# Mask with heads innermost from one DRAM line, and part of the first routing inside the attention's last pair

## The chip, the cores and the metric

The kernel runs on one core of one Trainium2 chip. The metric is the device time of an execution in microseconds; lower is better. Each core has TensorE (PE) for matrix multiplication, VectorE (DVE) and ScalarE (ACT) for elementwise work, GpSimd (POOL), SyncE (SP) which here only issues transfers, and 16 DMA engines that all queues share.

## The reference

Three stages follow one another. All data are float32.

```python
# 1: decayed linear attention, batch 2, 8 heads, 768 positions, head size 64
intra = (q k^T) * Dmask        # Dmask[i, j] = lam ** (i - j) for i >= j, else 0
out   = intra v + (q * lam ** (i + 1)) kv_state
kv_state = lam_block * kv_state + (k * rev_pow)^T v
# 2: top-1 mixture of 8 experts on x = out, 1536 rows of 512
logits = (x / |x|) @ (emb / |emb|).T / tau
idx    = argmax(logits);  gate = softmax(logits)[idx]
out    = gate * (relu(x @ w1[idx]) @ w2[idx])
# 3: top-2 mixture with noisy gates, other weights
noisy  = x @ w_gate + log1p(exp(x @ w_noise)) * noise
out    = sum over the two best experts of weight * (relu(x @ w1[e]) @ w2[e])
```

## The kernel before

**Attention.** It works in 12 tiles of 128 positions (6 tiles for each of the two batches, alternating), taken two at a time: six pairs, index `m`. A tile `t` arrives as one load of 1 MB (`qkv`), with queries and keys transposed, and keys and values by row. For each tile TensorE computes scores (L635), VectorE multiplies them with the decay mask (`mask_scores`, L929, two operations per tile, 512 elements each, one for even and one for odd heads), TensorE makes the outputs (state part L648, masked part L655) and the update of the state (L671), VectorE advances the state (L938), scales the next queries (L915) and decays the next keys (L921). ScalarE copies the outputs (L491), TensorE turns them into rows (L681), ScalarE keeps them in `x_all` (L496) and sums their squares (L498). TensorE scores the experts for the pair (L693) and VectorE keeps those logits (`keep_logits`, L945).

**The mask.** VectorE builds in `powz` (each partition the same) for each head a line of 257 numbers: 128 zeros, then lam to the power 0, 1, 2 and so on (L897 to L904). Partition `j` of the mask needs that line beginning at another place. The kernel stores 35 copies of the lines to DRAM (`pow_d`, ScalarE's queue, L471) and reads them back with four transfers (`load_mask`, L218), two on SP's queue and two on ScalarE's, each for every fourth partition, 8 heads of 128 numbers each. `qpow` (L474) is a copy of the positive powers.

**Weights of the first expert.** They come in eight pieces of 128x1024. ScalarE rounds a piece (L509 or L514) and VectorE takes the rest (`split_first`, L960). `PIECES` names the pieces that are handled in each pair, `LATE` those behind it.

**First routing.** After the sixth pair TensorE turns the logits of all 12 tiles (L725), ScalarE takes the roots of the norms (L511), and VectorE scales the logits (L1072 to L1074), finds each row's maximum (`best`, L985, one MAX per tile) and its index (`best_at`, L990, one per tile), counts the rows of each expert with TensorE's help (`count`, L733 and L734) and inverts the placement (L744), which gives `source`, the rows of each expert tile (L1049). GpSimd then fetches the first rows (L370), once the sources are known and all stores of `x_d` (L290) have landed. `keep_warm` (L866) is three matmuls of zeros that fill the time.

**Experts.** The two mixtures run their tiles of 128 rows through L761 to L784, three matmuls for each product.

Each engine runs its own stream in the written order, and waits only on semaphores. The order of work is thus the order of the code. `step(ins)` makes VectorE wait for its own instruction.

Of the kernel before, what the change touches and what calls it, by code (L numbers as in the profile page):

```python
# [14 lines left out]
P = 128  # L15
# [3 lines left out]
def moe_pipeline(nc, q_in, lam, emb, tau, gates, noise, w1, w2, out):  # L19
# [16 lines left out]
    SHIFTS = 4  # L36
    COPIES = P // SHIFTS + SHIFTS - 1
# [4 lines left out]
    with ctx:  # L42
# [7 lines left out]
        pow_d = nc.dram_tensor("pow_d", (COPIES, H, ROW), F32, kind="Internal").ap()  # L50
# [80 lines left out]
        mask = sb("mask", [P, H, P], at=att)  # L131
# [33 lines left out]
        powz = over_w("powz", [P, H, ROW])  # L165
# [61 lines left out]
        PIECES = [(0,), (1,), (2,), (3,), (4,), (5,)]  # L227
        LATE = (6, 7)
# [31 lines left out]
        def _(sp):  # L260
# [10 lines left out]

            load_qkv(0, 0)
            sp.dma_start(emb_s[:, 0, :], emb).then_inc(emb_in, 16)
            sp.wait_ge(pow_made, 1)
            load_qkv(1, 1)
            sp.wait_ge(pow_stored, 16)
            for b in range(0, SHIFTS, 2):
                load_mask(sp, b)
# [190 lines left out]
        def _(act):  # L469
            act.wait_ge(pow_made, 1)  # L470
            act.dma_start(pow_d, powz[0:COPIES, :, :]).then_inc(pow_stored, 16)  # L471
            for hh in range(2):
                part = slice(hh * DH, (hh + 1) * DH)
                nc.scalar.copy(qpow[part, :, :], powz[part, hh::2, P + 1:2 * P + 1]).then_inc(qpow_made, 1)  # L474
            act.wait_ge(pow_stored, 16)
            for b in range(1, SHIFTS, 2):
                load_mask(act, b)
# [3 lines left out]
            nc.scalar.activation(emb_n[:, 1:2], emb_n[:, 0:1], ACT.Sqrt).then_inc(emb_root, 1)  # L481
            def take_emb():
# [16 lines left out]

            for m in range(TT // 2):  # L500
# [9 lines left out]
            act.wait_ge(x_sq, TT)  # L510
            nc.scalar.activation(norm[:, 0, :], ssq[:, :], ACT.Sqrt).then_inc(rooted, 1)  # L511
# [113 lines left out]
        def _(pe):  # L625
# [77 lines left out]

            for t in range(2):
                scores(t)
            for m in range(TT // 2):
# [5 lines left out]
                if more:  # L712
                    update(2 * m + 1)
                if m == 0:
# [8 lines left out]
            pe.wait_ge(lg_kept, TT // 2)  # L723
            for m in range(TT // 2):
                last = pe.transpose(upd_ps[:, m * 64:(m + 1) * 64], lgA[:, m, :], ident[0:64, 0:64])  # L725
            last.then_inc(lg_turned, 1)
# [161 lines left out]
        def _(dve):  # L888
# [8 lines left out]
            nc.vector.memset(powz[:, :, 0:P], 0.0)  # L897
            step(nc.vector.memset(powz[:, :, P:P + 1], 1.0))

            dve.wait_ge(lam_in, 16)  # L900
            step(nc.vector.tensor_copy(powz[:, :, P + 1:P + 2], lam_b[:, :].unsqueeze(2)))
            n = 1
            while n < P:
                ins = nc.vector.tensor_tensor(out=powz[:, :, P + n + 1:P + 2 * n + 1], in0=powz[:, :, P + 1:P + n + 1],  # L904
                                              in1=powz[:, :, P + n:P + n + 1].to_broadcast([P, H, n]), op=ALU.mult)
# [12 lines left out]
            def decay_k(t):  # L918
# [3 lines left out]
                                        in1=mask[:, :, P - 1:P].to_broadcast([P, H, DH]),  # L922
# [23 lines left out]

            dve.wait_ge(emb_root, 1)
# [328 lines left out]
```

## Time and profile before

| What | Value |
|---|---|
| Median of 3 timed runs | 710.5 us (710.28 to 711.16) |
| Profiled execution | 712.04 us |
| Its span | 710.3 us |
| TensorE matmul busy | 648.2 us, 91% |
| VectorE busy | 355.1 us, 50% |
| ScalarE busy | 288.7 us, 41% |
| GpSimd busy | 197.0 us, 28% |
| Mean granted TensorE clock | 0.967 of full |

The span is from the first to the last instruction of the profiled execution; the rest of its time lies around it. A line such as L929 is line 929 of the kernel. An engine's busy time is the time in which one of its instructions was at work. The granted clock is the share of TensorE's full clock, 1.00 or 0.50, that it had in a stretch.

### The profile page before, as it was taken

How to read it: one execution, taken by the hardware profiler on the slowest of the kernel's cores; microseconds unless marked ns; L12 is line 12 of the kernel's file. 1: busy time of each engine (PE TensorE's matmuls, PEld its weight loads, DVE VectorE, ACT ScalarE, POOL GpSimd, SP SyncE). 2: the span in 40 equal slices, each digit the busy share in tenths (PEclk: the TensorE clock that was granted, in tenths of full speed). 3: DMA queues.
4: the chain of work that ended last, by engine and by line, in shares of the span. 5: the costliest groups of instructions: out<-in, count | busy, mean ns of one | idle time of the engine just before them, and what ended most of it. 6: DMA issues, size and time to landing. Idle time of an engine off the chain costs nothing.

```text
span 710.3 us, 13608 instructions
## 1 busy us (share of the span) xinstructions
PE 648.2 (91%) x3733; PEld 532.3 (75%) x3734; DVE 355.1 (50%) x628; ACT 288.7 (41%) x430; POOL 197.0 (28%) x291
## 2 busy tenths in 40 slices
PE   2999389999999999962999999999999999999994
PEld 2888258888888888651688888888888888888883
DVE  3888566565565656138543626235245444512211
ACT  2345616464556446131533535244244444422220
POOL 2000011222122122100333444343443535343332
PEclk9999779999999999985999999999999999999998
DMA  6977759756665561462551636427236371212110
GB/s 193 366 274 259 266 169 389 258 174 204 215 226 197 196 235 35 143 203 90 150 201 66 209 116 211 155 79 232 89 118 214 117 245 59 71 59 60 45 59 19
DMA packets 40004, 118.45 MB, mean 167 GB/s; under 512 B 9533, under 2 KB 10557, under 8 KB 38413
## 3 DMA queue, kind: packets, MB, share of 16 engines
q1 hardware_dynamic: 27222, 89.51, 37.4%
q0 software_dynamic: 10608, 28.08, 11.8%
q10 hardware_dynamic: 2154, 0.60, 0.4%
q8 instruction: 12, 0.20, 0.1%
q14 instruction: 8, 0.07, 0.0%
HBM read 103.40 MB, written 18.43 MB: 172 GB/s over the span
## 4 chain that ended last, share of the span: by engine, by line
PE 86%; DVE 5%; DMA 3%; ACT 2%; issue 2%; POOL 0%; ACTq 0%; SPq 0%; POOLq 0%; DVEq 0%
PE bank L782 11%; PE bank L761 11%; PE bank L784 11%; PE bank L763 11%; PE bank L783 11%; PE bank L762 11%; PE bank L771 5%; PE bank L752 3%; PE bank L655 2%; PE bank L648 2%; PE bank L635 2%; PE bank L866 1%; PE bank L681 1%; DVE at_row L1045 1%; DMA x_all<-x_d 1%
## 5 line engine op out<-in xcount | busy, mean ns | idle before, releaser
L761 PE MATMUL bank<-W,xTh 128*128 (+1 forms) x360 | 148.9, 414 | 2.8 <-DVE xTl L1091 2.8
L782 PE MATMUL bank<-W,hTh 128*128 (+1 forms) x360 | 140.7, 391 | 1.8 <-DVE yrow L1107 0.8
L763 PE MATMUL bank<-W,xTl 128*128 (+1 forms) x360 | 141.0, 392 | 0.0
L762 PE MATMUL bank<-W,xTh 128*128 (+1 forms) x360 | 140.6, 390 | 0.0
L784 PE MATMUL bank<-W,hTl 128*128 (+1 forms) x360 | 140.4, 390 | 0.0
L783 PE MATMUL bank<-W,hTh 128*128 (+1 forms) x360 | 140.1, 389 | 0.0
L526 ACT ACTIVATE hrow<-bank 128x512 f32<-128x512 f32 x90 | 53.7, 597 | 148.1 <-PE bank L763 148.1
L530 ACT CAST hTh<-bank 128x512 fp32r<-128x512 f32 x90 | 52.8, 587 | 148.9 <-PE bank L771 148.8
L1097 DVE TENSOR_TENSOR hTl<-bank,hTh 128x512 fp32r<-128x512 f32 x90 | 62.1, 690 | 94.2 <-ACT hTh L530 94.1
L1091 DVE TENSOR_TENSOR xTl<-bank,xTh 128x512 fp32r<-128x512 f32 x47 | 32.5, 692 | 117.4 <-ACT xTh L522 117.4
L782 PEld LDWEIGHTS bank<-W,hTh 128*128 128x128 f32 x360 | 67.6, 188 | 18.1 <-issue 4.3
L1114 DVE TENSOR_TENSOR W<-raw,W 128x1024 f32 (+1 forms) x60 | 69.6, 1221 | 19.7 <-ACT W L536 19.7
L763 PEld LDWEIGHTS bank<-W,xTl 128*128 128x128 f32 x360 | 67.5, 188 | 15.3
L761 PEld LDWEIGHTS bank<-W,xTh 128*128 128x128 f32 x360 | 67.8, 188 | 14.5 <-DVE xTl L1091 3.3
L784 PEld LDWEIGHTS bank<-W,hTl 128*128 128x128 f32 x360 | 67.6, 188 | 14.0
L783 PEld LDWEIGHTS bank<-W,hTh 128*128 128x128 f32 x360 | 67.6, 188 | 13.7
L762 PEld LDWEIGHTS bank<-W,xTh 128*128 128x128 f32 x360 | 68.0, 189 | 11.5
L418 POOL DMA_INDIRECT out_dram<-yrow,picked_target x29 | 34.0, 1171 | 131.5 <-DVE yrow L1107 116.5
L1114 DVE TENSOR_TENSOR W<-x_all,W 128x1024 f32 (+1 forms) x60 | 69.3, 1219 | 0.0
L536 ACT CAST W<-raw 128x1024 f32 (+1 forms) x60 | 59.6, 1045 | 11.0 <-issue 11.0
L536 ACT CAST W<-x_all 128x1024 f32 (+1 forms) x60 | 59.9, 1055 | 0.0
L771 PE MATMUL bank<-ident,hrow 128*128 128x128 f32 x360 | 54.0, 272 | 0.8 <-ACT hrow L526 0.8
(164 smaller groups left out, 639.1 us busy)
## 6 DMA issues: line engine op xcount, KB each, us to landing
raw<-moe_w_dram SPq DMA_DIRECT2D x64, 512.0 KB, 6.1
x_all<-moe_w_dram SPq DMA_DIRECT2D x64, 512.0 KB, 6.0
qkv<-att_in_dram SPq DMA_DIRECT2D x12, 1024.0 KB, 6.9
x_d<-x_all SPq DMA_DIRECT2D x12, 256.0 KB, 8.2
out_dram<-zeros SPq DMA_DIRECT2D x1, 3072.0 KB, 13.3
x_all<-x_d SPq DMA_DIRECT2D x12, 256.0 KB, 5.7
xrow<-x_d,picked_ids POOLq DMA_INDIRECT x45, 4.0
gate_row<-gates_d,picked_gate POOLq DMA_INDIRECT x29
```

The lines of the kernel that those rows point to most:

```text
L526: nc.scalar.activation(hrow[:, half, :], h_ps[half][:, :], ACT.Relu).then_inc(relu_done[s][half], 1)
L530: nc.scalar.copy(hTh[:, 4 * half:4 * half + 4, :], split4(ht_ps[half][:, :])).then_inc(h_hi[s][half], 1)
L536: nc.scalar.copy(hi, raw[c]).then_inc(rounded, 1)
L761: pe.matmul(h_ps[half][:, :], xTh[:, k, :], hi, start=(k == 0), stop=False)
L762: pe.matmul(h_ps[half][:, :], xTh[:, k, :], lo, start=False, stop=False)
L763: last = pe.matmul(h_ps[half][:, :], xTl[:, k, :], hi, start=False, stop=(k == KD - 1))
L771: last = pe.transpose(ht_ps[half][:, k * P:(k + 1) * P], hrow[:, half, k * P:(k + 1) * P], ident[:, :])
L782: pe.matmul(y_ps[:, :], hTh[:, k, :], hi, start=(k == 0), stop=False)
L783: pe.matmul(y_ps[:, :], hTh[:, k, :], lo, start=False, stop=False)
L784: last = pe.matmul(y_ps[:, :], hTl[:, k, :], hi, start=False, stop=(k == KF - 1))
L1097: nc.vector.tensor_tensor(out=hTl[:, part, :], in0=split4(ht_ps[half][:, :]), in1=hTh[:, part, :], op=ALU.subtract).then_inc(h_lo[s][half], 1)
L1114: nc.vector.tensor_tensor(out=Wf[:, ds(at + WN, PC)], in0=raw[c], in1=Wf[:, ds(at, PC)], op=ALU.subtract).then_inc(piece_split, 1)
```

## The change

The mask's layout in SBUF becomes position by head in place of head by position, and so does that of `powz`. One line of 8 KB goes to DRAM, and partition `j` reads 4 KB of it, beginning `j + 1` positions in. For that the keys and values are laid out backward within each tile of 128 (in the host's preparation, where the arrays were rearranged before too), so partition `j` holds position `127 - j`. The mask is read in four transfers of 32 neighbouring partitions. The multiply in `mask_scores` takes the mask with heads innermost.

The embeddings' load is issued first, the second tile's load no longer waits for the table of powers, ScalarE loads the table for Sqrt at its start and does the embeddings' norm ahead of the stores, and the copies into `qpow` come behind the mask's transfers. Two constants of the ranking are made before attention.

In the sixth pair no piece is handled any more; piece 5 is handled with 6 and 7. Roots, scaled logits, maxima and indices of the first eight tiles are taken within the sixth pair: TensorE turns their logits after the outputs of tile 11, and VectorE does the rest ahead of the last `keep_logits`.

```diff
-        pow_d = nc.dram_tensor("pow_d", (COPIES, H, ROW), F32, kind="Internal").ap()
+        pow_d = nc.dram_tensor("pow_d", (1, ROW * H), F32, kind="Internal").ap()
-        mask = sb("mask", [P, H, P], at=att)
+        mask = sb("mask", [P, P, H], at=att)
...
-            eng.dma_start(mask[b::SHIFTS, :, :],
-                          bass.AP(tensor=pow_d.tensor, offset=b * (H * ROW - 1) + P,
-                                  ap=[[H * ROW - SHIFTS, P // SHIFTS], [ROW, H], [1, P]])).then_inc(mask_in, 16)
+            n = P // BANDS
+            eng.dma_start(mask[b * n:(b + 1) * n, :, :].rearrange("p i h -> p (i h)"),
+                          bass.AP(tensor=pow_d.tensor, offset=(b * n + 1) * H,
+                                  ap=[[H, n], [1, P * H]])).then_inc(mask_in, 16)
...
-        PIECES = [(0,), (1,), (2,), (3,), (4,), (5,)]
-        LATE = (6, 7)
+        PIECES = [(0,), (1,), (2,), (3,), (4,), ()]
+        LATE = (5, 6, 7)
+        EARLY = 8
...
+            def take_roots(lo, hi):
+
+                act.wait_ge(x_sq, hi)
+                nc.scalar.activation(norm[:, 0, lo:hi], ssq[:, lo:hi], ACT.Sqrt).then_inc(rooted, 1)
...
+                if 2 * m == EARLY:
+                    take_roots(0, EARLY)
...
+            def turn_logits(pairs):
+
+                pe.wait_ge(lg_kept, pairs[-1] + 1)
+                for m in pairs:
+                    last = pe.transpose(upd_ps[:, m * 64:(m + 1) * 64], lgA[:, m, :], ident[0:64, 0:64])
+                last.then_inc(lg_turned, 1)
...
                 if more:
                     update(2 * m + 1)
+                else:
+                    turn_logits(range(0, EARLY // 2))
...
                     last = nc.vector.tensor_tensor(out=am[b][:, hh, :, :], in0=split4(scores_ps[b][hh][:, :]),
-                                                   in1=mask[:, hh::2, :], op=ALU.mult)
+                                                   in1=mask[:, :, hh::2].rearrange("p i h -> p h i"), op=ALU.mult)
...
+                else:
+                    dve.wait_ge(misc_in, 64)
+                    step(nc.vector.reciprocal(tau_c[:, 1:2], tau_c[:, 0:1]))
+                    unit_logits(0, 0, EARLY)
+                    best(range(0, EARLY))
+                    best_at(range(0, EARLY))
                 keep_logits(m)
...
+            unit_logits(1, EARLY, TT)
+            best(range(EARLY, TT))
...
+            best_at(range(EARLY, TT))
             route(0)
             targets(0)
             split_first(LATE[0])
+            split_first(LATE[1])
...
+    def backward(a):
+        return a.reshape(B, H, C, 128, DH)[:, :, :, ::-1, :].reshape(B, H, S, DH)
-    q, k, v = inputs["q"], inputs["k"], inputs["v"]
+    q, k, v = inputs["q"], backward(inputs["k"]), backward(inputs["v"])
```

VectorE before, from the last multiplies with the mask (`am`) to the cast of the indices (`idx`); `lgA` holds the logits of a pair, `mx` and `mi` the maxima and their indices:

```order
L929 TENSOR_TENSOR am_61<-bank,mask 128x512 x2
L945 COPY lgA<-bank 64x128
L960 TENSOR_TENSOR W<-x_all,W 128x1024
L945 COPY lgA<-bank 64x128
L960 TENSOR_TENSOR W<-x_all,W 128x1024
...
L1072 TENSOR_SCALAR norm<-norm 128x12
L1073 RECIPROCAL norm<-norm 128x12
L1074 SCALAR_TENSOR_TENSOR logits<-bank,tau_c,norm 128x96
L985 MAX mx<-logits 128x8 x12
L1078 TENSOR_TENSOR shifted<-logits,mx 128x96
L990 MAX_INDEX mi<-mx,logits 128x8 x12
L1005 CAST idx<-mi 128x12
```

VectorE after the change, the same place:

```order
L942 TENSOR_TENSOR am_61<-bank,mask 128x512 x2
L958 COPY lgA<-bank 64x128
L976 TENSOR_TENSOR W<-x_all,W 128x1024
...
L985 SCALAR_TENSOR_TENSOR logits<-bank,tau_c,norm 128x64
L991 MAX mx<-logits 128x8 x8
L996 MAX_INDEX mi<-mx,logits 128x8 x8
L958 COPY lgA<-bank 64x128
...
L985 SCALAR_TENSOR_TENSOR logits<-bank,tau_c,norm 128x32
L991 MAX mx<-logits 128x8 x4
L1099 TENSOR_TENSOR shifted<-logits,mx 128x96
L996 MAX_INDEX mi<-mx,logits 128x8 x4
L1037 CAST idx<-mi 128x12
```

Eight maxima and eight index searches now stand ahead of the last copy into `lgA`, and the second split of a piece has left this place.

SP's queue before, at the program's start; `qkv_49` to `qkv_52` are the four buffers of tiles:

```order
L261 DMA lam_b<-lam_dram 128x8
L263 DMA qkv_49<-att_in_dram 128x2048
L273 DMA emb_s<-moe_expert_emb_dram 8x512
L263 DMA qkv_50<-att_in_dram 128x2048
L218 DMA mask<-pow_d 32x8x128 x2
```

SP's queue after the change, the same place:

```order
L262 DMA lam_b<-lam_dram 128x8
L273 DMA emb_s<-moe_expert_emb_dram 8x512
L264 DMA qkv_49<-att_in_dram 128x2048
L264 DMA qkv_50<-att_in_dram 128x2048
L218 DMA mask<-pow_d 32x1024 x2
```

The embeddings go ahead of the first tile, and a mask transfer has 32 rows of 1024 numbers in place of 32 times 8 rows of 128.

TensorE after the change, at the end of attention (before, L681 with all eight turns followed the last L655, and six transposes of `lgA` came behind the expert scores):

```order
L662 MATMUL bank<-am_61,qkv_52 64x128 x8
L715 MATMUL bank<-ident,lgA 128x64 x4
L688 MATMUL bank<-ident,xT 128x128 x8
L700 MATMUL bank<-xT,enT 32x128 x8
L715 MATMUL bank<-ident,lgA 128x64 x2
```

Four of the six transposes of logits have moved ahead of the turning of tiles 10 and 11.

## Rows read from the trace of the kernel before

**Rows 1.** The page, part 4: shares of the chain by engine.

```profile
PE 86%; DVE 5%; DMA 3%; ACT 2%; issue 2%; POOL 0%; ACTq 0%; SPq 0%; POOLq 0%; DVEq 0%
```

**Rows 2.** The chain in time, head: start us, us, what.

```profile
7.05 5.03 DMA pow_d<-powz
...
12.84 4.60 DMA mask<-pow_d
17.46 1.30 DVE am L929 x2
```

**Rows 3.** Transfers: issued as, by which queue, count, KB each, us to landing.

```profile
lam_b<-lam_dram SPq DMA_DIRECT2D x1, 4.0 KB, 2.6
```

**Rows 4.** Timeline, SP's queue in the head: start us, us issuing, queue, line.

```profile
7.05 0.35 SPq L263 DMA_DIRECT2D qkv<-att_in_dram  x1
...
12.09 1.61 SPq L218 DMA_DIRECT2D mask<-pow_d  x2
```

**Rows 5.** Busy time by engine in one pair; VectorE's timeline in a pair.

```profile
38.84:48.64 9.80, 9.58 (x138) 8.36 (x136) 8.43 (x18) 4.73 (x10) 0.00 (x0) 1.00 0.86 312
...
32.78 0.69 DVE L915 TENSOR_TENSOR qs<-qkv,qpow 128x512 f32<-128x512 f32 x1
33.38 0.69 DVE L921 TENSOR_TENSOR kdec<-qkv,mask 128x512 f32<-128x512 f32 x1
...
38.96 1.29 DVE L929 TENSOR_TENSOR am<-bank,mask 128x512 f32<-128x512 f32 x2 [0.83 <-PE bank L635]
```

**Rows 6.** VectorE's groups by shape: busy us, mean ns of one.

```profile
L1218 DVE TENSOR_TENSOR gates_k<-oh,top_gate 128x96 f32<-128x96 f32 x2 | 0.7, 378 | 0.0
L1030 DVE TENSOR_REDUCE slot_f<-cum 128x24 f32<-128x192 f32 x1 | 0.6, 618 | 0.0
...
L1053 DVE TENSOR_REDUCE eg<-past 128x32 f32<-128x256 f32 x1 | 0.4, 420 | 0.0
...
L1030 DVE TENSOR_REDUCE slot_f<-cum 128x12 f32<-128x96 f32 x1 | 0.3, 313 | 0.0
...
L1222 DVE TENSOR_TENSOR gates_t<-gates_k 128x96 f32<-128x96 f32 x1 | 0.3, 258 | 0.0
...
L1085 DVE TENSOR_REDUCE denom<-shifted 128x12 f32<-128x96 f32 x1 | 0.2, 247 | 0.0
```

**Rows 7.** VectorE's timeline between attention and routing, and the chain's index searches.

```profile
76.31 0.28 DVE L945 COPY lgA<-bank 64x128 f32<-64x128 f32 x1 [5.35 <-PE bank L693]
...
77.61 1.22 DVE L960 TENSOR_TENSOR W<-x_all,W 128x1024 fp32r<-128x1024 f32 x1 [1.02 <-ACT W L509]
...
79.17 0.15 DVE L1072 TENSOR_SCALAR norm<-norm 128x12 f32<-128x12 f32 x1
...
79.97 0.92 DVE L985 MAX8 mx<-logits 128x8 f32<-128x8 f32 x12
...
81.18 1.65 DVE mi L990 x13
...
82.86 0.17 DVE L1005 CAST idx<-mi 128x12 f32<-128x12 uint32 x1
```

**Rows 8.** TensorE's timeline at the end of attention.

```profile
73.22 0.65 PE L681 MATMUL bank<-ident,xT 128*128 128x128 f32 x4
...
76.65 0.59 PE L725 MATMUL bank<-ident,lgA 64*128 64x64 f32 x6 [0.39 <-DVE lgA L945]
```

**Rows 9.** L290's last two stores: time to landing; VectorE's timeline, the sources.

```profile
L290 SPq DMA_DIRECT2D x_d<-x_all x2: 459/466/472, 75.5 to 76.0; - x2
...
DMA to landing us min/median/max: 9.0/9.4/9.8
...
90.52 0.18 DVE L1049 CAST source<-bank 128x20 uint32<-128x20 f32 x1 [0.43 <-PE bank L744]
```

**Rows 10.** Busy time by engine, clock, DMA: two stretches about the gap.

```profile
78.00:80.00 2.00, 0.00 (x0) 0.00 (x0) 1.90 (x8) 1.98 (x3) 0.00 (x0) 0.79 1.01 246
...
96.00:98.00 2.00, 0.60 (x5) 0.34 (x3) 0.69 (x1) 0.59 (x1) 0.62 (x2) 0.95 0.34 133
```

More of the change, by code:

```diff
@@ L35, in moe_pipeline @@
     ROW = 2 * P + 1
[L36 to L37 removed]
+    BANDS = 4
     GMAX = [k * TT + E - 1 for k in TOPK]
@@ L270, in load_raw @@
                 sp.dma_start(raw[to], src).then_inc(raw_in[to], 16)
+            sp.dma_start(emb_s[:, 0, :], emb).then_inc(emb_in, 16)
             load_qkv(0, 0)
-            sp.dma_start(emb_s[:, 0, :], emb).then_inc(emb_in, 16)
-            sp.wait_ge(pow_made, 1)
             load_qkv(1, 1)
             sp.wait_ge(pow_stored, 16)
-            for b in range(0, SHIFTS, 2):
+            for b in range(0, BANDS, 2):
                 load_mask(sp, b)
@@ L469, in _ @@
         def _(act):
[L470 to L477, printed above, removed]
+            nc.scalar.preload_act_table(ACT.Sqrt)
             act.wait_ge(emb_in, 16)
@@ L481, in _ @@
             nc.scalar.activation(emb_n[:, 1:2], emb_n[:, 0:1], ACT.Sqrt).then_inc(emb_root, 1)
+            act.wait_ge(pow_made, 1)
+            act.dma_start(pow_d, powz[0:1, :, :].rearrange("p i h -> p (i h)")).then_inc(pow_stored, 16)
+            act.wait_ge(pow_stored, 16)
+            for b in range(1, BANDS, 2):
+                load_mask(act, b)
+            for hh in range(2):
+                part = slice(hh * DH, (hh + 1) * DH)
+                nc.scalar.copy(qpow[part, :, :], powz[part, P + 1:2 * P + 1, hh::2].rearrange("p i h -> p h i")).then_inc(qpow_made, 1)
             def take_emb():
@@ L509, in _ @@
                     nc.scalar.copy(first_piece(c)[0], raw[c]).then_inc(first_rounded, 1)
-            act.wait_ge(x_sq, TT)
-            nc.scalar.activation(norm[:, 0, :], ssq[:, :], ACT.Sqrt).then_inc(rooted, 1)
+            take_roots(EARLY, TT)
             for c in LATE:
@@ L722, in _ @@
                     scores(2 * m + 3)
[L723 to L726, printed above, removed]
+            turn_logits(range(EARLY // 2, TT // 2))
             def count(s):
@@ L921, in decay_k @@
                 nc.vector.tensor_tensor(out=kdec[b][:, :, :], in0=qkv[j][:, 2, :].rearrange("p (h d) -> p h d", h=H),
-                                        in1=mask[:, :, P - 1:P].to_broadcast([P, H, DH]),
+                                        in1=mask[:, P - 1, :].unsqueeze(2).to_broadcast([P, H, DH]),
                                         op=ALU.mult).then_inc(k_decayed, 1)
@@ L945, in keep_logits @@
                 nc.vector.tensor_copy(lgA[:, m, :], lg_ps[0:64, 0:P]).then_inc(lg_kept, 1)
+            dve.wait_ge(consts_made, 1)
+            nc.vector.tensor_copy(ones_r[:, :], ones[:, :])
+            nc.vector.tensor_tensor(out=ranker[:, :], in0=upper[:, :], in1=ones[:, :], op=ALU.subtract)
             dve.wait_ge(emb_root, 1)
@@ L960, in split_first, with unit_logits, best, best_at @@
                 nc.vector.tensor_tensor(out=lo, in0=raw[c], in1=hi, op=ALU.subtract).then_inc(first_split, 1)
+            def unit_logits(n, lo, hi):
+                dve.wait_ge(rooted, n + 1)
+                dve.wait_ge(lg_turned, n + 1)
+                step(nc.vector.tensor_scalar(norm[:, 1, lo:hi], norm[:, 0, lo:hi], 1e-6, None, ALU.add))
+                step(nc.vector.reciprocal(norm[:, 2, lo:hi], norm[:, 1, lo:hi]))
+                turned = upd_ps[:, 0:TT * 32].rearrange("p (t e) -> p t e", t=TT)
+                step(nc.vector.scalar_tensor_tensor(out=logits[:, lo:hi, :], scalar=tau_c[:, 1:2], in0=turned[:, lo:hi, 0:E],
+                                                    in1=norm[:, 2, lo:hi].unsqueeze(2).to_broadcast([P, hi - lo, E]),
+                                                    op0=ALU.mult, op1=ALU.mult))
+            def best(tiles):
+                for t in tiles:
+                    last = nc.vector.max(mx[:, t, :], logits[:, t, :])
+                step(last)
+            def best_at(tiles):
+                for t in tiles:
+                    last = nc.vector.max_index(mi[:, t, :], mx[:, t, :], logits[:, t, :])
+                step(last)
             dve.wait_ge(qpow_made, 2)
@@ L981, in over_experts @@
                 return ap.unsqueeze(2).to_broadcast([P, TT, E])
-            def best(tiles):
-                for t in tiles:
-                    last = nc.vector.max(mx[:, t, :], logits[:, t, :])
-                step(last)
-            def best_at(tiles):
-                for t in tiles:
-                    last = nc.vector.max_index(mi[:, t, :], mx[:, t, :], logits[:, t, :])
-                step(last)
             def targets(s):
```

30 lines of the change are left out of this document (8 added, 22 removed).

## The prediction

> **What bounds the kernel now.** I read the page first, its chain by engine: TensorE carries 86% of the chain that ended last [rows 1]. So a microsecond off any other engine counts only where TensorE has nothing to do. There are two such stretches that the change touches, and the chain in order of time shows both: the head, before the first attention tile, and the stretch between attention and the first expert tile. In the head the chain is three links [rows 2]: the table of powers goes to DRAM (7.05 us, 5.03 us long), the mask is read back (the second load of a queue, issued at 12.84, lands after 4.60), and the first mask multiply starts at 17.46. In the gap the chain is VectorE's: from the last logits' copy at 76.31 to the chosen indices at 82.86 [rows 7], 6.55 us. Between them lies the attention, where TensorE takes 9.58 of the 9.80 us of a pair of tiles and VectorE 8.43 [rows 5]. VectorE is thus not the bound there, but its margin is small, and that is where this change can give back what it wins.
>
> **Head.** The store now takes one row of 8 KB (8 x 257 x 4 bytes) in place of 35. Its price from below is the load of lam, 4 KB, alone on the queues: 2.6 us [rows 3]; from above what it costs now, 5.03. I take 2.9, near the small transfer, plus a little because the second tile's load, now issued 5 us earlier than its 7.05 [rows 4], is still under way then. The mask's four loads, two on SP and two on ACT, now have 32 rows of 4 KB each instead of 256 pieces of 512 B. Issuing two on SP took 1.61 us; the qkv load beside it, 128 rows, took 0.35 [rows 4], so I take 0.4 each and 0.8 for both. The second load is then issued 0.4 us after the first instead of 0.75, and I give it 3.2 us to land instead of 4.60 (the lam load's 2.6 below, 4.60 above). The path from 7.05 to the landing is 2.9 + 0.1 + 0.4 + 3.2 = 6.6 us; before it is 12.84 + 4.60 - 7.05 = 10.4. Gain 3.8 us; bounds 4.9 (2.6 + 0.4 + 2.5) and, with both transfers as slow as now, 0.3. The same order of the queues lets the first two score sets, the qpow copies and the embeddings' norm finish before the mask; none of them becomes last: the second qkv load is issued 5 us earlier, while the mask comes 3.8 earlier. The copies of qpow may read slower in the new layout, but are wanted only after the first update, some 4 us later. The table load of ScalarE that goes was off the path.
>
> **Attention: the multiply with the mask.** Heads innermost means that each of the 24 multiplies reads its mask with a step of eight fp32, 32 B. Before, all streams of it are dense: two take 1.29 us together [rows 5]. No row shows a step of 32 B over many elements. The nearest rows are VectorE operations with a large step [rows 6]. At 48 B, the reduce of 96 elements takes 313 ns against 247 dense: 66/96 = 0.69 ns more per element. At 96 B, the multiply of gates (its first operand steps over 24 columns) takes 378 ns against 258 dense: 1.25 ns more. The reduce of 192 elements at 96 B takes 618; dense it would be about 352 (between 247 for 96 and 420 for 256): 1.39 ns more. Over 512 elements that is 0.35, 0.64 or 0.71 us per multiply; from below it is nothing. The nearest in step says 0.35, the nearest in kind 0.64; I take the middle, 0.50.
>
> What 0.50 costs depends on VectorE's margin. Of 9.80 us it is busy 8.43, so 1.37 is idle; an operation's 0.69 us overlaps its successor, which starts 0.60 later [rows 5], so each of the two idle stretches really has some 0.07 more: 1.5 us. The first two multiplies stand on the path (tile 0's, as the mask arrives): 2 x 0.50 = 1.0. Then each later pair has four: 4 x 0.50 = 2.0 us against 1.5, so VectorE becomes the pace and a pair grows by 0.5. Five pairs have such multiplies, but the first of them begins with VectorE's slack unspent, so I count four: 4 x 0.5 = 2.0. Sum +3.0 us. The rule is 2d + 4(4d - 1.5) for d above 0.375, 2d below.
>
> The rows say that a long step costs 0.69 to 1.39 ns per element. The Trainium skill says so too ("Advanced Engine Details and Errata", Memory Cachelines): SBUF has lines of 16 bytes, and an access that lands on a different line each time pays a penalty. At 32 B each element has its own line, as at 48 and 96 B, so by the rule the three steps would cost alike, while the rows rise with the step. Taken as alike at the multiply's price of 1.25 ns, the sum would be +5.5 in place of +3.0, which is the third rival below.
>
> **End of attention.** The path from 76.31 to 82.86 loses [rows 7]: the split of piece 5 and the wait for its rounding (77.61 on, 1.22 long), the constants behind it, eight of twelve MAX (0.92/12 = 0.077 each), eight of twelve index searches (1.65/12 = 0.137 each). What stays after the last logits' copy: to the transposes 0.34 and two of them 0.25 (six take 0.59 [rows 8]), hand-over 0.1, the three norm steps 0.6 (0.80 now, on 12 tiles), four MAX 0.4, the shift 0.18, four searches 0.6 and a hand-over 0.1: 2.6 us. 6.55 - 2.6 = 3.95. Against it, TensorE now does four logits' transposes between the last outputs and the turn of tile 10 (73.22 [rows 8]): 0.4 us, and ScalarE's copy and the turn of tile 11 follow on it, so 0.45 is lost. Net 3.5 us. The early block on VectorE is hidden: it starts at about 73.8, needs 0.7 + 0.72 + 1.2 = 2.6 us and ends at 76.4, before the last logits at 76.7; VectorE stood idle there for 5.35 us up to 76.31 [rows 7]. If the cover failed wholly it would cost 2.6. The square root of eight tiles, 0.2 us, falls in a pair where ScalarE waits for TensorE. The two other moved pieces go behind the targets: 1.22 us more of splitting there, after the sources at 90.52 [rows 9]; VectorE's one operation of 0.69 us within 96 to 98 [rows 10] is that of the first expert tile, and the dozen small ones of routing fill only about 2 us of that stretch, so it is hidden. The loads that wait for these pieces start later, and serve the second expert, not the first.
>
> What is late next? The fetch of the first expert rows waits for the last x store as well as for the sources. The last store is issued at 76.0 and takes up to 9.8 us, so it lands at about 85.8 [rows 9]; the sources are known at 90.52. Taken back by 3.5 that is 87.0, the store, 0.45 later, is in at 86.3: 0.7 us of margin. And the clock: it falls from 1.00 to 0.50 within 78 to 80 us, after TensorE's last transposes, and is back within 96 to 98 [rows 10], just as the expert matmuls begin. The full level is 2.4 GHz, the lower 1.2. When it comes back relative to the first matmuls may shift, so I allow 0.7 us either way.
>
> **Sum.** -3.8 (head) + 3.0 (attention) - 3.5 (end) = -4.3 us. The profiled execution took 712.04 us, so it would take 707.7; the median of the three timed runs is 710.5, 1.5 lower, and I carry the difference over: **706.2 us**. Behind the first expert tile nothing changes.
>
> **The rivals.**
> 1. The step is cheap (d at most 0.35, as the 48 B row says, or less). For it: the cost rises with the step, and 32 B is the shortest. Against it: that is a straight line drawn through two kinds of operation, and neither has so many elements. Cost 0.7 or less, sum -6.6: 703.9.
> 2. The change does only half of what it says at the end: a store of x becomes last. For it: the margin of 0.7 us. Against it: the loads queued around the stores become fewer by one. If the last store lands 2.4 us later than reckoned, 1.7 of the 3.5 us go: -2.6, 707.9.
> 3. The step costs what the 96 B rows say (d 0.64 to 0.71): 1.3 + 4 x 1.06 = 5.5 to 6.8. Sum -1.8 to -0.5: 708.7 to 710.0. For it: the same kind of operation. Against it: three times the step.
> 4. Slower: one line in DRAM. All 128 rows of the mask now come out of the same 8 KB, where before they came out of 35 copies; if one place of DRAM answers slowly, the mask's landing sets the head. The price: the gain of 4.3 is gone when the mask takes 3.2 + 4.3 = 7.5 us to land. Less the 2.6 of a small load that is 512 KB in 4.9 us, 107 GB/s. At 60 GB/s it takes 8.7 + 2.6 = 11.3 us, and the kernel is 3.8 us slower than before: 714.3. For it: nothing in the trace reads one line so often. Against it: lam is read by all partitions in 2.6 us, though only 4 KB.
>
> **How the numbers follow.** Forecast 0.52 (its own range 705.0 to 708.0), rival 1 0.24, rival 2 0.06, rival 3 0.12, rival 4 0.06. This kernel can be told apart from no change at about 0.2%, 1.4 us. Below 709.1 lie the forecast, rivals 1 and 2 and part of rival 3: 0.83. Within 1.4 us: most of rival 3 and a mild form of rival 4, 0.11. Slower: 0.06. The range 702.3 to 710.0 leaves out the best head with a free step on one side, and rival 4 on the other.
>
> **What would show it.** The first mask multiply at 13.6 us instead of 17.46 shows the head; after 17, rival 4. The mean of the 24 multiplies, 0.69 now, shows d at once: 1.19 forecast, 1.04 rival 1, 1.33 or more rival 3. The pair of 9.80 us should become 10.3; if it stays 9.80, the step is under the margin. From the last logits' copy to the index cast there should be 2.6 us, and the index search of eight tiles should end before the copy. The forecast is wrong if the pair's length does not follow the multiply, or if TensorE in the gap waits for a transfer and not for VectorE.

## The result, and the profile after

The changed kernel takes 704.1 us (median of four runs, 702.77 to 704.83) against 710.83 for the kernel before (four runs, 710.28 to 711.24). The ratio is 0.9904, with a 95% interval of 0.9887 to 0.9921: 6.7 us faster. The forecast was 4.3 us, from 710.5 to 706.2. The measured time lies in its whole range of 702.3 to 710.0, but outside the 705.0 to 708.0 that it gave its own mechanism.

The profiled execution took 704.83 us, with a span of 703.1. The shares of its chain answer to [rows 1]:

```profile
PE 84%; DMA 5%; DVE 5%; issue 3%; ACT 2%; POOL 1%; ACTq 0%; POOLq 0%; SPq 0%; DVEq 0%
```

The chain's head, in order of time (start us, us, what), answers to [rows 2]:

```profile
7.04 2.08 DMA pow_d<-powz
...
9.54 4.24 DMA mask<-pow_d
13.80 2.05 DVE am L942 x2
```

The store has shrunk from 5.03 to 2.08 us. The second mask load of the queue is issued at 9.54 in place of 12.84. The first multiplies begin at 13.80 in place of 17.46, but take 2.05 us for two instead of 1.30.

VectorE's groups by shape and ScalarE's (busy us, mean ns of one, idle before them), the kernel before and then the changed one:

```profile
L929 DVE TENSOR_TENSOR am<-bank,mask 128x512 f32<-128x512 f32 x24 | 15.4, 685 | 5.5 <-PE bank L635 4.6 <-DMA mask<-pow_d 0.9
...
L474 ACT COPY qpow<-powz 64x512 f32<-64x512 f32 x2 | 1.2, 618 | 0.0
```

```profile
L942 DVE TENSOR_TENSOR am<-bank,mask 128x512 f32<-128x512 f32 x24 | 24.6, 1081 | 5.3 <-DMA mask<-pow_d 5.2
...
L482 ACT COPY qpow<-powz 64x512 f32<-64x512 f32 x2 | 2.2, 1118 | 5.1 <-DMA pow_d<-powz 5.1
```

A multiply with the mask takes 1.08 us; dense it took 0.69. The price of the new layout on VectorE is in this line: 24 x 0.396 = 9.5 us of work. ScalarE's copies of the powers nearly doubled too, from 0.62 to 1.12 us each, where nothing waits for them: both are done at 12.3 us, and the first multiply starts at 13.80.

One pair, busy time by engine (stretch, its length, then PE, PEld, DVE, ACT, POOL, clock, DMA share, GB/s), answers to [rows 5]:

```profile
45.21:55.01 9.80, 9.58 (x138) 8.36 (x137) 9.80 (x19) 4.73 (x10) 0.00 (x0) 1.00 0.74 276
```

The pair is still 9.80 us, but VectorE is now busy for all of it. TensorE does as before.

The end of attention, first TensorE's timeline and then VectorE's (start us, us, engine, line), answers to [rows 7, 8]:

```profile
69.72 0.46 PE L715 MATMUL bank<-ident,lgA 64*128 64x64 f32 x4
```

```profile
70.32 0.17 DVE L982 TENSOR_SCALAR norm<-norm 128x8 f32<-128x8 f32 x1 [1.99 <-PE bank L715]
...
71.09 0.65 DVE L991 MAX8 mx<-logits 128x8 f32<-128x8 f32 x8
...
72.79 0.16 DVE L996 FIND_INDEX8 mi<-mx,logits 128x8 uint32<-128x8 f32 x1
...
73.28 0.28 DVE L958 COPY lgA<-bank 64x128 f32<-64x128 f32 x1 [0.33 <-PE bank L700]
74.09 0.17 DVE L982 TENSOR_SCALAR norm<-norm 128x4 f32<-128x4 f32 x1 [0.53 <-PE bank L715]
...
76.05 0.17 DVE L1037 CAST idx<-mi 128x12 f32<-128x12 uint32 x1
```

The early block ends with the search at 72.79 and VectorE then idles 0.33 us for the last logits, so the block is covered. From the last logits' copy to the index cast there are 2.77 us in place of 6.55.

Set side by side, the two profiled executions give where the 7.2 us of span went:

| Stretch | Before, us | After, us | Difference |
|---|---|---|---|
| start to first mask multiply | 17.46 | 13.80 | -3.66 |
| to the last masked outputs (L655, now L662) | 54.74 | 54.90 | +0.16 |
| to the last logits' copy | 4.11 | 4.58 | +0.47 |
| to the index cast | 6.55 | 2.77 | -3.78 |
| to the first expert matmul (97.90, now 90.35) | 15.04 | 14.30 | -0.74 |
| to the end | 612.4 | 612.75 | +0.35 |

Two rows stand out against the forecast. The attention costs 0.16 us up to its last masked outputs, where 3.0 had been forecast. And the way from the indices to the first expert matmul is 0.74 us shorter although its instructions are the same. The stretches about the gap and the first counting matmul, of the changed kernel and then of the kernel before, show where that arose:

```profile
76.00:78.00 2.00, 0.42 (x2) 0.30 (x2) 1.31 (x7) 1.97 (x3) 0.00 (x0) 0.98 0.88 313
...
88.00:90.00 2.00, 0.95 (x5) 0.50 (x4) 0.84 (x4) 0.59 (x1) 0.18 (x1) 0.96 0.84 229
...
76.56 0.31 PE L746 MATMUL bank<-oh,ranker 128*128 128x96 f32 x1 [2.62 <-DVE oh L1040]
```

```profile
83.38 0.45 PE L733 MATMUL bank<-oh,ranker 128*128 128x96 f32 x1 [6.14 <-DVE oh L1008]
```

Before, TensorE had already been at half clock when it counted the experts' rows at 83.38 [rows 10 for the fall]. After, it counts them at 76.56, still at full clock (0.98 over 76 to 78), and the clock is back at the beginning of 88 to 90, when the first rows are turned at 88.35. The first counting matmul takes 0.31 us in place of 0.45, and the turn of the first rows 0.60 in place of 0.91. Up to the sources 0.24 us are saved, from there to the turn of the first rows 0.19, and behind it 0.31. The fetch of the rows has no part in it: TensorE can load them 3.53 us after GpSimd's issue before and 3.58 after.

### The profile page after: what moved, and what is told of

The parts are those of the page before. It is cut to its first block, busy times and chain, and to the rows that moved or that the text cites. A ratio compares the mean times of both kernels' runs of the same rounds, so it can differ in the third digit from the quotient of the medians.

```text
span 703.1 us, 13613 instructions
## 1 busy us (share of the span) xinstructions
PE 648.1 (92%) x3733; PEld 531.4 (76%) x3734; DVE 363.8 (52%) x631; ACT 288.6 (41%) x430; POOL 195.9 (28%) x291
## 4 chain that ended last, share of the span: by engine, by line
PE 84%; DMA 5%; DVE 5%; issue 3%; ACT 2%; POOL 1%; ACTq 0%; POOLq 0%; SPq 0%; DVEq 0%
PE bank L795 11%; PE bank L797 11%; PE bank L796 11%; PE bank L774 11%; PE bank L776 11%; PE bank L775 11%; PE bank L784 5%; PE bank L765 3%; PE bank L662 2%; DMA acc<-out_dram,picked_target 2%; PE bank L655 2%; PE bank L642 2%; PE bank L879 1%; PE bank L688 1%; DMA out_dram<-yrow,picked_target 1%
## 5 line engine op out<-in xcount | busy, mean ns | idle before, releaser
L370 POOL DMA_INDIRECT xrow<-x_d,picked_ids x45 | 44.8, 997 | 35.6 <-POOL picked_ids L376 35.6
```

What stands on the lines that cost most here:

```text
L370: nc.gpsimd.indirect_dma_start(out=xrow[:, :], out_offset=None, in_=(x_d, x2_d)[s], in_offset=bass.IndirectOffsetOnAxis(ap=ids, axis=0)).t ...
```

## The experiments

These runs were made on three chips, and each kernel's ratio is to the kernel before on the same chip. Times of one program scatter more than in the four runs above: the kernel before took 707.7 to 717.7 us in 49 runs. Much of the scatter arises where no edit reaches. From the first expert matmul to the end, the profiled executions in the table below took between 610.6 and 615.1 us, in no order that follows the edits; why they differ is open. So the places in the profiled executions carry the argument, one execution for each row, and ratios stand beside them. All places are in us:

| Kernel | First mask multiply | Last logits' copy | Index cast | First expert matmul | Ratio to before, 95% |
|---|---|---|---|---|---|
| before | 17.46 | 76.31 | 82.86 | 97.90 | |
| whole change, first run | 13.80 | 73.28 | 76.05 | 90.35 | 0.9904 (0.9887 to 0.9921) |
| whole change, again | 13.24 | 73.32 | 76.09 | 91.07 | 0.9877 (0.9845 to 0.9908) |
| mask alone | 13.10 | 72.71 | 79.24 | 94.27 | 0.9913 (0.9885 to 0.9942) |
| routing alone | 17.40 | 76.56 | 79.33 | 94.20 | 0.9979 (0.9959 to 1.0) |
| one line, heads outer | 13.86 | 72.77 | 75.54 | 90.13 | 0.9893 (0.9847 to 0.9939) |
| the same, again | 13.77 | 72.41 | 75.17 | 89.49 | 0.99 (0.9875 to 0.9925) |
| the same, no copy of lam | 14.06 | 73.26 | 76.03 | 90.95 | 0.992 (0.9891 to 0.9948) |
| queue order alone | 16.46 | 74.64 | 81.18 | 95.49 | 0.995 (0.9927 to 0.9973) |
| 32 copies of the line | 14.47 | 74.51 | 77.27 | 92.23 | one run, no interval |
| second tile's load held | 15.40 | 75.28 | 78.05 | 92.87 | one run, no interval |
| whole change, one more VectorE op | 13.69 | 75.42 | 78.18 | 93.07 | 0.9894 (0.9865 to 0.9924) |
| before, one more VectorE op | 17.49 | 76.00 | 82.54 | 97.34 | 0.9982 (0.9944 to 1.002) |

**The whole change again.** No edit.

> The changed kernel itself, as the yardstick on the chip of the runs beside it. Both theories: 6.7 us faster than the kernel before (its timed runs so far: 704.1 against 710.83), within 1 us.

The median was 705.21 us against 713.41. The ratio makes that 8.8 us faster, and its interval of 6.6 to 11.1 just holds the 6.7 of the first result. By the trace the first expert matmul is 6.8 us earlier than in the kernel before.

**Does the gain split in two?** The first kernel has the mask's part alone (all edits to mask, `powz`, `pow_d`, the queues' order and the host's backward layout), the second the routing's part alone.

> The kernel before with the mask's part alone: heads innermost, one line, backward keys and values, the new order of the queues; the routing stays. Theory A (the three parts add): the mask lands 3.6 us earlier, the first two mask multiplies give back 0.8, attention's pairs stay at 9.80 us, so 2.9 us faster. Theory B (VectorE has no margin left, so the split of piece 5 and the routing behind it suffer as well): gain under 2.2 us, with a pair over 9.85.

> The kernel before with the routing's part alone: eight tiles chosen in the last pair, piece 5 later, two constants earlier; the mask stays as before (35 copies, heads outermost). Theory A (the parts add): from the last logits' copy to the index cast 2.8 us in place of 6.55, and 0.45 lost on TensorE, so 3.3 us, plus what TensorE's clock gives: it falls later after a shorter stop, some 0.5 us; 3.8 us faster. Theory B (the clock's gain needs the whole change): 3.3 us or less.

The mask alone brings the first expert matmul 3.63 us forward, the routing alone 3.70. Their sum is 7.33; the whole change gave 7.55 and 6.83. By the places the parts add, as theory A says. The pairs stay at 9.80 in the mask's kernel. The timed runs divide the gain otherwise: the mask alone is 6.2 us faster (0.9913, interval 4.1 to 8.2), more than the 2.9 expected and more than its trace shows, and the routing alone 1.5 us (0.9979, interval 0 to 2.9), less than the 3.8 expected and less than its trace shows. Their sum, 7.7, lies in the interval of the whole change. So the timed runs bear out the sum, and the split rests on one profiled execution each; the routing's was the fastest of its kernel's 12 runs and the mask's the second slowest of 8. The trace shows the routing's part plainly: 2.77 us from copy to cast in it too. Theory B of the mask's kernel falls; that of the routing's (3.3 us or less) fits its timed ratio and not its trace, and stays undecided.

**What does the long step cost on the path?** The changed kernel with heads outermost in the line, in `powz` and in the mask, so that every read is dense again:

```diff
-        mask = sb("mask", [P, P, H], at=att)
+        mask = sb("mask", [P, H, P], at=att)
...
-            eng.dma_start(mask[b * n:(b + 1) * n, :, :].rearrange("p i h -> p (i h)"),
-                          bass.AP(tensor=pow_d.tensor, offset=(b * n + 1) * H,
-                                  ap=[[H, n], [1, P * H]])).then_inc(mask_in, 16)
+            eng.dma_start(mask[b * n:(b + 1) * n, :, :],
+                          bass.AP(tensor=pow_d.tensor, offset=b * n + 1,
+                                  ap=[[1, n], [ROW, H], [1, P]])).then_inc(mask_in, 16)
```

> The changed kernel, but with heads outermost again in powz, in the line and in the mask: one line of 8 KB in DRAM, each partition reads 8 pieces of 512 B of it, and all VectorE and ScalarE reads are dense. Theory A (the step costs 0.40 us a multiply, and only the first two are on the path): multiplies at 0.69 us, VectorE idle again for some 1.4 us a pair, the pair still 9.80; the first outputs gain 0.8 us, less what the transfer in 512 B pieces takes longer (its issue 0.8 us longer, landing up to 1.1 later). Between 0.8 us faster and 0.4 slower than the whole change. Theory B (the step costs also in later pairs): over 1 us faster than the whole change.

> The kernel with one line and heads outermost once more, beside the run without the copy on the same chip. Theory A: first multiply at 13.9, last logits' copy at 72.8, within 1 us of its first run's time against the kernel before (ratio 0.9893). Theory B: its place 0.5 us ahead of the whole change was chance, and the last logits' copy comes at 73.3 or later.

The head of the first run's chain:

```profile
7.05 2.00 DMA pow_d<-powz
...
9.48 4.35 DMA mask<-pow_d
13.86 1.30 DVE am L942 x2
```

The multiplies take 0.69 us again. The first one starts at 13.86 and 13.77, against 13.80 and 13.24 in the two runs of the whole change, and the last logits' copy is 0.5 to 0.9 us earlier. The first two multiplies alone cost 0.75, so the step costs nothing further on that these places show: theory A of both. Something else falls out. The mask's transfers again have 256 pieces of 512 B each, yet two issues on SP take 0.84 us, against 0.79 with 32 rows of 4 KB and 1.61 in the kernel before, and the last one lands after 4.35 and 4.17 us, against 4.24 and 3.72. So the long rows are not what made the issue short. What else in the new transfers did (neighbouring partitions, one line as the source) was not separated. In timed runs the two kernels cannot be told apart (0.9893 and 0.99 against 0.9904 and 0.9877). The dense reads of one line, which the backward layout makes possible, keep all of the gain and give VectorE its margin back.

**Is the margin really gone?** One more multiply of 512 elements in each of the first five pairs, in both kernels (its buffer `spare` and a wait for the zeros are the rest of the edit):

```diff
                     for b in range(2):
                         mask_scores(2 * m + 2 + b)
+                    nc.vector.tensor_tensor(out=spare[:, :], in0=zeros[:, :], in1=zeros[:, :], op=ALU.mult)
```

> The changed kernel with one more VectorE multiply of 512 elements (0.60 us) in each of the first five pairs; its result is not used. Theory A (with the long step VectorE has no margin left): pairs grow from 9.80 to 10.4 us from the second one on, and the last logits come 2.4 to 3.0 us later. Theory B (the full row is only a late VectorE, TensorE still has slack behind it): pairs stay at 9.80 to 9.9.

> The kernel before with the same additional VectorE multiply (0.60 us) in each of the first five pairs. Theory A (1.5 us of margin a pair): pairs stay at 9.80, no change in time, 0 +- 1 us. Theory B (the margin cannot be used, as every operation there is waited for): pairs grow by up to 0.6 us, 2 to 3 us slower.

TensorE's timeline of the whole change with that operation: the state's outputs of two neighbouring pairs, and then VectorE's share of the pair (columns as above):

```profile
46.08 1.16 PE L656 MATMUL bank<-qs,state 128*128 128x128 f32 x8
...
56.48 1.16 PE L656 MATMUL bank<-qs,state 128*128 128x128 f32 x8
```

```profile
46.08:56.48 10.40, 9.79 (x138) 8.36 (x137) 10.40 (x20) 4.72 (x10) 0.00 (x0) 1.00 0.76 257
```

And the kernel before with the same operation:

```profile
48.33:58.13 9.80, 9.58 (x139) 8.36 (x137) 8.97 (x19) 4.72 (x10) 0.00 (x0) 1.00 0.82 298
```

The same 0.60 us makes the pair 10.40 us in the one and leaves it at 9.80 in the other. Theory A of both. The last logits' copy of the whole change comes 2.1 us later (75.42 against 73.32), a little under the 2.4 expected, because the first pair grew less (35.70 - 25.42 = 10.28) and the first pair's outputs came 0.16 us earlier. In timed runs these 2 us do not show (0.9894 against 0.9877, taken on another chip, and 0.9904).

**What made the store and the mask's transfers faster?** Three kernels: the line stored 32 times, each row reading its own copy; the second tile's load held until the powers are made; and the kernel before with nothing but the order on SP's queue.

```diff
-        pow_d = nc.dram_tensor("pow_d", (1, ROW * H), F32, kind="Internal").ap()
+        pow_d = nc.dram_tensor("pow_d", (P // BANDS, ROW * H), F32, kind="Internal").ap()
...
-                                  ap=[[H, n], [1, P * H]])).then_inc(mask_in, 16)
+                                  ap=[[ROW * H + H, n], [1, P * H]])).then_inc(mask_in, 16)
...
-            act.dma_start(pow_d, powz[0:1, :, :].rearrange("p i h -> p (i h)")).then_inc(pow_stored, 16)
+            act.dma_start(pow_d, powz[0:P // BANDS, :, :].rearrange("p i h -> p (i h)")).then_inc(pow_stored, 16)
```

```diff
             load_qkv(0, 0)
+            sp.wait_ge(pow_made, 1)
             load_qkv(1, 1)
```

```diff
+            sp.dma_start(emb_s[:, 0, :], emb).then_inc(emb_in, 16)
             load_qkv(0, 0)
-            sp.dma_start(emb_s[:, 0, :], emb).then_inc(emb_in, 16)
-            sp.wait_ge(pow_made, 1)
             load_qkv(1, 1)
```

> The changed kernel, but the line is stored 32 times (263 KB) and each row of a band of 32 reads its own copy, still 4 KB in one piece. Theory A (small store is the gain, one line is no slower to read than many): the store takes 4 to 5.3 us in place of 2.1, the mask's landing after its issue stays at 3.7 to 4.2. First mask multiply 2 to 3 us later than in the whole change. Theory B (reading one line by all 128 rows is slow): the landing after the issue falls below 3.3 us.

> The changed kernel, but the load of the second tile waits again for the powers (issued at 7.05 in place of 2.1). Theory A (the store's gain is its size): the store of 8 KB still lands in under 2.6 us, but the mask's transfers now share the DMA engines with that load, so the mask lands up to 1 us later. Theory B (the store was slow because it ran beside that load): the store takes over 3.5 us again.

> The kernel before with only the order on SP's queue changed: embeddings first, and the second tile's load not held until the powers are made. 35 copies, heads outermost, 512 B pieces stay. Theory A (the store was slow beside that load, and the mask's transfers too): the store lands in 2.8 to 3.3 us in place of 5.0 to 5.3, the mask 5.2 us behind it as before; first mask multiply at 15.2 +- 0.4, about 2.3 us earlier. Theory B (the copies' size is what cost): store over 4.5 us, first multiply at 16.8 or later.

The chains' heads of the three, in this order:

```profile
7.04 2.81 DMA pow_d<-powz
10.26 4.20 DMA mask<-pow_d
14.47 2.05 DVE am L942 x2
```

```profile
7.04 1.45 DMA pow_d<-powz
8.91 6.47 DMA mask<-pow_d
15.40 2.05 DVE am L943 x2
```

```profile
7.05 3.58 DMA pow_d<-powz
11.39 5.05 DMA mask<-pow_d
16.46 1.30 DVE am L928 x2
```

With 32 copies the store takes 2.81 us, 0.7 more than with one, where 4 to 5.3 were expected from its size; the first multiply is 0.7 to 1.2 us later than in the whole change, where 2 to 3 were expected. The landing of the mask stays at 4.20. So one line read by all 128 rows is not slower than 32 copies, and the forecast's slow rival is refuted. With the second tile's load held until the store is issued, the store is faster still, 1.45 us, but the mask then waits beside that load for 6.47 us, and the first multiply is 1.6 and 2.2 us later than in the two runs of the whole change, where up to 1 was expected. The order alone, with all copies and the 512 B pieces, moved the first multiply by 1.0 us, between the two theories' values: the store improved from 5.03 to 3.58 us, above the 2.8 to 3.3 expected, and the mask did not improve (5.05).

Size and order of the store can be set side by side, from one to six executions in a cell (us from the store's issue to its landing, and place of the first multiply):

| Store | Second tile's load held | Second tile's load early |
|---|---|---|
| 35 copies, 281 KB | 5.03 to 5.34, 17.40 to 17.49 | 3.58, 16.46 |
| one line, 8 KB | 1.45, 15.40 | 1.89 to 2.10, 13.10 to 13.86 |

The small line with its new mask transfers alone gives 2.1 us, the order alone 1.0, and both together 3.6 to 4.4: neither explains the gain by itself, and together they give somewhat more than their sum. In the kernel with the order alone the first expert matmul came 2.4 us earlier; 0.67 of the difference arose between the first multiply and the last logits' copy, and 0.7 behind the index cast. TensorE reached its later rate at about 21.4 us there and at about 24.6 in the kernel before, and the turn of the first rows took 0.60 us in place of 0.91, so both parts lie where TensorE's clock differed, and neither is a gain of the order.

**The copy of lam.** It takes 1.09 us for 8 elements, in the head's chain. In the kernel before:

```profile
3.52 1.09 DVE powz L901
```

As a multiply by the ones beside it, in the kernel with one line and heads outer:

```diff
-            step(nc.vector.tensor_copy(powz[:, :, P + 1:P + 2], lam_b[:, :].unsqueeze(2)))
+            step(nc.vector.tensor_tensor(out=powz[:, :, P + 1:P + 2], in0=powz[:, :, P:P + 1], in1=lam_b[:, :].unsqueeze(2), op=ALU.mult))
```

> The kernel with one line and heads outermost (all reads dense), and the 8-element copy of lam into powz (1.09 us) written as a multiply by the ones beside it. Theory A (the copy waits for GpSimd's memsets, and a multiply does not): 0.17 us in place of 1.09, so the powers, the store and the mask are 0.9 us earlier, and the whole 0.9 us faster than that kernel. Theory B (it is the first read after the transfer that is slow): still about 1.1 us, no gain.

```profile
3.53 0.17 DVE L914 TENSOR_TENSOR powz<-powz,lam_b 128x8 f32<-128x8 f32 x1 [1.49 <-DMA lam_b<-lam_dram]
```

```profile
6.15 3.06 DMA pow_d<-powz
9.64 4.40 DMA mask<-pow_d
14.06 1.30 DVE am L942 x2
```

The multiply takes 0.17 us, and the store is issued 0.9 us earlier. But it lands at 9.21, where it landed before (7.05 + 2.10 = 9.15 in the kernel beside it). The second tile's load, issued at about 2.1, is in at the same time: TensorE starts that tile's scores at 9.28. That the store waited for this load is likely and not shown by a run of its own. The ratio, 0.992 against 0.99, shows no gain either. Theory A is right about the operation and wrong about the whole, and theory B falls, since the multiply is the first read after the transfer too. For the cause of the slow copy there is one more row: in twelve profiled executions it starts between 3.50 and 3.67 us and ends each time at 4.60 to 4.62, just behind GpSimd's last memset, which ends at 4.57. That fits a wait for GpSimd; no run moved the memsets, so it is not shown.

**The cost of a step by itself.** Multiplies behind the last tile, one per step:

```diff
             stage(1)
...
+            step(nc.vector.tensor_tensor(out=dst, in0=ps, in1=Wf[:, 0:4096:8], op=ALU.mult))
...
```

> The changed kernel with VectorE multiplies behind the last tile (results unused): 512 elements, first operand in PSUM, second from SBUF at steps of 1, 2, 3, 4, 5, 6, 7, 8, 12, 16 and 24 fp32; then both from SBUF at 1, 8, 24; then rows of 8 at steps of 8, 12 and 24, 64, 96 and 192 elements. Theory A (cost rises with the step, about 0.0145 ns a byte and element): 0.69 us at 1, 0.85 at 4, 1.08 at 8, 1.25 at 12, 1.9 at 24. Theory B (a line of 16 B is the border, the Trainium skill's rule in Advanced Engine Details and Errata, Memory Cachelines): dense price up to 3, the full price from 4 on and flat behind it, about 1.08 at 8, 12, 16 and 24.

VectorE's timeline, in one execution; L1250 to L1260 have steps of 1, 2, 3, 4, 5, 6, 7, 8, 12, 16 and 24 fp32, and L1264 to L1266 rows of 8 at steps of 8, 12 and 24:

```profile
699.78 0.69 DVE L1250 TENSOR_TENSOR raw<-bank,W 128x512 f32<-128x512 f32 x1
700.50 0.69 DVE L1251 TENSOR_TENSOR raw<-bank,W 128x512 f32<-128x512 f32 x1
701.23 0.83 DVE L1252 TENSOR_TENSOR raw<-bank,W 128x512 f32<-128x512 f32 x1
702.09 1.05 DVE L1253 TENSOR_TENSOR raw<-bank,W 128x512 f32<-128x512 f32 x1
...
706.44 1.06 DVE L1257 TENSOR_TENSOR raw<-bank,W 128x512 f32<-128x512 f32 x1
707.54 1.04 DVE L1258 TENSOR_TENSOR raw<-bank,W 128x512 f32<-128x512 f32 x1
708.61 1.00 DVE L1259 TENSOR_TENSOR raw<-bank,W 128x512 f32<-128x512 f32 x1
709.65 1.42 DVE L1260 TENSOR_TENSOR raw<-bank,W 128x512 f32<-128x512 f32 x1
...
714.73 0.32 DVE L1265 TENSOR_TENSOR raw<-hrow,W 128x96 f32<-128x96 f32 x1
715.08 0.62 DVE L1266 TENSOR_TENSOR raw<-hrow,W 128x192 f32<-128x192 f32 x1
```

The price is nothing up to a step of 2, part of it at 3, and 0.36 us from 4 on (16 B), flat up to 16: about 0.7 ns per element. Theory A, the straight line, is refuted; theory B holds from 4 to 16 fp32, but it had the dense price at 3 (measured 0.83), and 24 fp32 costs twice as much (0.73 us), in long runs and in rows of 8 alike (L1266: 0.62 us for 192 elements, against 0.32 for 96 at step 12). Why 24 is dearer stays open.

## Why the prediction was right or wrong

**Head: right, by compensation of its terms.** Forecast 3.8 us, measured 3.66. The store took 2.08 instead of 2.9, the second mask load landed after 4.24 instead of 3.2. That the two errors nearly cancel (0.82 and 1.04 us) is luck. The store's lower bound, 2.6 us from the load of lam, was not one: that load was not alone on the queues, as the forecast has it, since the first tile's load was issued 0.45 us behind it, and stores of 8 KB took 1.45 to 2.1. The second tile's load, which I had counted as a small addition to the store, lands at the same time as it (TensorE starts that tile's scores at 9.10, and the store lands at 9.12). Behind the mask's transfers SP issues the next two tiles' loads at 9.97, as before; that these made the landing longer than 3.2 is not shown. The two issues took 0.79 us, as reckoned, but not for the reason given: with 256 pieces of 512 B they took 0.84.

**The price of the step: mis-sized.** The step that failed is "the nearest in step says 0.35, the nearest in kind 0.64; I take the middle, 0.50". Measured were 0.40 in the kernel and 0.36 alone. The row at 96 B, on which the middle rested, is at the one step of the probe that costs twice as much as the others. The row nearest in step, 48 B, gave 0.35. The shape that I saw in the rows, a rise with the step, was wrong up to 64 B. The Trainium skill's rule ("Advanced Engine Details and Errata", Memory Cachelines), that an access on a different 16-byte line each time pays, fits the probe from 4 to 16 fp32, if each such access is taken to cost alike; I had only priced it by the wrong row. At 24 fp32 the measurement (0.73 us more, against 0.36) and an equal price differ, and the measurement decides.

**Attention: the same step carried on, and luck in the first two tiles.** Forecast +3.0, with a pair of 10.3 us. Measured +0.16 up to the last outputs, with pairs of 9.80. The first two multiplies cost 0.75 us, of the predicted 1.0. The pairs did not grow: 4 x 0.40 = 1.6 us is just what the margin, estimated at 1.5, could bear, and VectorE is busy for 9.80 of 9.80. That the margin ends there is shown by the additional operation, which lengthens the pair by its whole 0.60. By the forecast's own rule a price of 0.40 gives 0.8 + 4 x 0.1 = 1.2 us. Of the 1.04 us between that and the measured 0.16, 0.4 are the pairs. The other 0.6 lie in the first two tiles, where TensorE, counted from its first masked outputs, reached its later rate 1.7 us sooner than in the kernel before (the last section has the places). In the second run of the whole change it was only 0.1 us sooner, and there attention costs 0.76 us up to the last masked outputs: the price of the first two multiplies, and nothing else. The mechanism's cost is thus 0.76, not 0.16.

**End of attention: right to 0.2 us.** Forecast 3.95 and 0.45 of loss; measured 3.78 (2.77 in place of 6.55, where 2.6 were forecast) and 0.47. The early block was hidden with 0.33 us to spare; the forecast said 0.3. The stores of x did not become last: the sources are known at 83.47, and GpSimd issues the first fetch at 84.54, the same 1.07 us behind them as before.

**The clock: an allowance that luck turned to a gain.** I allowed 0.7 us either way; it gave 0.74 in the profiled execution. In the second run of the whole change the clock had fallen to 0.50 before the counting at 76.61, which took 0.45 us, and the first expert matmul came 15.0 us behind the index cast, as before the change. So this part is not a gain to count on.

**The rivals.** Rival 1, a cheap step, came nearest: 703.9 us against 704.1, with d at 0.40 rather than at most 0.35. That its time is met to 0.2 us is luck in part: it had 0.7 us for the attention, close to the 0.76 without the clock's share, but the 0.6 and 0.74 us that the clock gave in this execution were in no sum. I gave it 0.24 and the forecast 0.52, and it should have been the forecast, since the row at 48 B spoke for it. Rival 3 falls with the multiplies of 1.08 us and the probe, rival 4 with the mask's landing after 4.24 us and the 32 copies, and rival 2 with the fetch that waits for nothing new.

## What to carry to other kernels

Before an engine that is not the bound is made slower, work out its idle time in one period of the loop, and treat it as a threshold: here 0.40 us on four operations was free, and the next 0.60 us cost 0.60 each pair. When a load is moved forward, look at which transfer it then runs beside; the same 8 KB store took 1.45 us with the second tile's load issued at the same time, 2.1 with it issued 5 us ahead, and 3.1 when the store itself came 0.9 us sooner. A profiled execution holds the clock's moments too, here 0.6 and 0.74 us of them: take a second one before a gain is ascribed to the change. And where a new layout makes a transfer cheaper, ask if the transfer needs that inner order at all: one line with heads outermost served as well and left VectorE its reads dense.

## What the runs showed of the hardware

- VectorE's multiply of 512 fp32 with one SBUF operand at a step takes 0.69 us at steps of 1 and 2, 0.83 at 3, 1.05 at 4 to 8, 1.04 at 12, 1.00 at 16 and 1.42 at 24. ScalarE's copy of 64x512 at a step of 8 takes 1.12 us in place of 0.62.
- 128 rows reading one line of 8 KB in DRAM land 4.24 and 3.72 us after the last issue of a queue, and from 32 copies after 4.20. In 256 pieces of 512 B for each transfer, out of one line, they land after 4.35 and 4.17.
- In the two profiles above TensorE's granted clock reads 1.00 from the start, but the first matmuls run at about half their later rate. The changed kernel's first scores and, in the kernel before, those of a later tile:

```profile
6.66 2.08 PE L642 MATMUL bank<-qkv 64*128 64x128 f32 x16 [6.66 <-DMA qkv<-att_in_dram]
```

```profile
35.07 1.16 PE L635 MATMUL bank<-qkv 64*128 64x128 f32 x16
```

  Sixteen of them take 2.08 us and later 1.16. The reading of 1.00 does not fit the matmuls there: the second run of the whole change reads 0.50, the lower level (1.2 GHz), from 16 to 20 us, and its sixteen masked outputs take 1.98 us, as they do in the changed kernel's first run (1.97), which reads 1.00. The later rate is reached at about 20.0 us in the first run of the whole change, at 21.1 in its second, and at 24.6 in the kernel before, and that moves what follows by up to 0.6 us. A comparison of attention's length has that in it.
